# GpSimd's operations in the second MLP, issued in pieces of 256 columns

## The diff under test

Five helpers of GpSimd issue their `tensor_tensor` in several pieces of 256 columns (`KP`) in place of one operation of 512, 768 or 1024 columns. The semaphore is still raised once, by the last piece. Arithmetic, order and waits stay; the weight sums (`weight_sums`) had 256 columns already.

```diff
             def weight_lows(n, half):
                 pool.wait_ge(wp_hi_ready[half], 2 * n + 1)
-                nc.gpsimd.tensor_tensor(wp_lo[half][:, 0:3 * KP], part(half, 0, 3),
-                                        wp_hi[half][:, 0:3 * KP].bitcast(F32), ALU.subtract).then_inc(wp_ready[half], 1)
+                for i in range(3):
+                    cols = slice(i * KP, (i + 1) * KP)
+                    last = nc.gpsimd.tensor_tensor(wp_lo[half][:, cols], part(half, i),
+                                                   wp_hi[half][:, cols].bitcast(F32), ALU.subtract)
+                last.then_inc(wp_ready[half], 1)
                 pool.wait_ge(wp_hi_ready[half], 2 * n + 2)
-                nc.gpsimd.tensor_tensor(wp_lo[half][:, 3 * KP:], s_of_part(0, 4),
-                                        wp_hi[half][:, 3 * KP:].bitcast(F32), ALU.subtract).then_inc(wp_ready[half], 1)
+                for i in range(4):
+                    cols = slice((3 + i) * KP, (4 + i) * KP)
+                    last = nc.gpsimd.tensor_tensor(wp_lo[half][:, cols], s_of_part(i),
+                                                   wp_hi[half][:, cols].bitcast(F32), ALU.subtract)
+                last.then_inc(wp_ready[half], 1)
 
             def out_weight_low(n):
                 pool.wait_ge(wo_hi_ready, n + 1)
-                nc.gpsimd.tensor_tensor(wo_lo[:, n % 2, :, :].rearrange("p f d -> p (f d)"), stage2[:, 2, :],
-                                        wo_hi[:, n % 2, :, :].rearrange("p f d -> p (f d)").bitcast(F32),
-                                        ALU.subtract).then_inc(wo_ready, 1)
+                for i in range(4):
+                    cols = slice(i % 2 * KP, i % 2 * KP + KP)
+                    last = nc.gpsimd.tensor_tensor(wo_lo[:, n % 2, i // 2, cols], stage2[:, 2, i * KP:(i + 1) * KP],
+                                                   wo_hi[:, n % 2, i // 2, cols].bitcast(F32), ALU.subtract)
+                last.then_inc(wo_ready, 1)
 
             def gate_product(n, at, tile, sig):
 
                 pool.wait_ge(sig_ready, 4 * n + at + 1)
-                nc.gpsimd.tensor_tensor(sg[:, sig, :], c_of[0][:, tile, :], sg[:, sig, :],
-                                        ALU.mult).then_inc(t_ready, 1)
+                for cols in (slice(0, KP), slice(KP, TB)):
+                    last = nc.gpsimd.tensor_tensor(sg[:, sig, cols], c_of[0][:, tile, cols], sg[:, sig, cols], ALU.mult)
+                last.then_inc(t_ready, 1)
 
             def x_part_sum(to, first, second, op):
-                nc.gpsimd.tensor_tensor(to, first, second, op).then_inc(xt_ready, 1)
+                for k in range(2):
+                    for cols in (slice(0, KP), slice(KP, TB)):
+                        last = nc.gpsimd.tensor_tensor(to[:, k, cols], first[:, k, cols], second[:, k, cols], op)
+                last.then_inc(xt_ready, 1)
```

## What the kernel has to compute

```python
def _moe2_ref(x, w_gate, w_val, w_out):      # x 3072x512, w_gate and w_val 512x1536, w_out 1536x512
    g = x @ w_gate
    silu = g * (1.0 / (1.0 + np.exp(-g)))
    val = x @ w_val
    return silu * val @ w_out

def reference(...):
    x = _attn_ref(q, k, v, mem_k, mem_v)      # 4 x 8 heads x 768 x 64, reshaped to 3072x512
    x = _moe_ref(x, w_in, w_out, s, b)        # first MLP: s * relu(x @ w_in)**2 + b, then @ w_out
    return _moe2_ref(x, w_gate, w_val, w_out)
```

## Baseline

| What | Before |
|---|---|
| time, median of 3 runs | 1211.25 us (1210.82 to 1212.82) |
| profiled execution: its own time, its span | 1213.96 us, 1212.1 us |
| busy in the whole span: PE, DVE, ACT, POOL | 96%, 56%, 40%, 40% |
| PE busy, 655 to 790 us (pass 1) | 131.77 of 135 us |
| PE busy, 790 to 840 us (to pass 2) | 42.33 of 50 us, granted clock 0.90 |
| PE busy, 840 to 980 us (pass 2) | 139.15 of 140 us |
| PE busy, 980 to 1030 us (to pass 3) | 43.43 of 50 us, granted clock 0.93 |
| PE busy, 1030 to 1195 us (pass 3) | 165.00 of 165 us |
| POOL busy, 1030 to 1195 us | 109.31 of 165 us, 80 instructions |

### One profiled run, no edit

The page is one execution under the profiler, slowest core; times in us unless marked ns, Lnnn a source line. Parts: engine busy times, 40 slices in busy tenths (PEclk is TensorE's granted clock), DMA queues, the critical chain, the costliest instruction groups (busy, mean ns, idle before and its releaser), DMA issues.

```text
span 1212.1 us, 16538 instructions
## 1 busy us (share of the span) xinstructions
PE 1163.6 (96%) x6408; PEld 948.1 (78%) x6408; DVE 679.0 (56%) x883; ACT 480.6 (40%) x729; POOL 485.2 (40%) x344
## 2 busy tenths in 40 slices
PE   4899999999999999999997999997999997999998
PEld 3688888888888888888886788776888876888887
DVE  5444443444343434342264777776777779777775
ACT  3455443443353344444454333344333333333331
POOL 4454000000000000010238777868777786777761
PEclk8899999999999999999998999998999998999999
DMA  8344111121121121110202311111231112311101
GB/s 236 97 122 137 69 40 35 49 92 35 36 71 47 58 70 36 45 57 35 87 1 88 122 52 53 52 53 54 90 123 56 59 40 68 105 53 52 53 18 70
DMA packets 28588, 82.26 MB, mean 68 GB/s; under 512 B 3296, under 2 KB 3680, under 8 KB 27744
## 3 DMA queue, kind: packets, MB, share of 16 engines
q1 hardware_dynamic: 27648, 74.92, 19.7%
q10 hardware_dynamic: 864, 6.29, 1.3%
HBM read 68.62 MB, written 12.58 MB: 67 GB/s over the span
## 4 chain that ended last, share of the span: by engine, by line
PE 87%; issue 4%; POOL 3%; DVE 2%; ACT 2%; DMA 1%; SPq 0%; DVEq 0%; POOLq 0%; ACTq 0%
PE ps L594 8%; PE ps L597 8%; PE ps L596 8%; PE ps L548 7%; PE ps L523 7%; PE ps L525 7%; PE ps L524 7%; PE ps L549 7%; PE ps L550 7%; PE ps L613 5%; PE ps L615 5%; PE ps L614 5%; PE ps L516 2%; PE ps L504 2%; PE ps L491 1%
## 5 line engine op out<-in xcount | busy, mean ns | idle before, releaser
L412 POOL TENSOR_TENSOR s_part<-stage 128x256 f32<-128x256 f32 x36 | 39.7, 1102 | 421.2 <-DMA stage<-w 418.8
L956 DVE TENSOR_TENSOR c_half<-ps,c_half 128x512 f32<-128x512 f32 x180 | 123.7, 687 | 76.0 <-PE ps L597 45.1
L913 DVE TENSOR_SCALAR hid<-hid,sb_col 128x512 f32<-128x512 f32 x96 | 55.6, 579 | 197.4 <-ACT hid L735 197.4
L548 PE MATMUL ps<-hid_hi,w_hi 128*128 128x512 f32 x384 | 154.5, 402 | 3.9 <-DVE hid_lo L921 3.9
L523 PE MATMUL ps<-x_hi,w_hi 128*128 128x512 f32 x384 | 153.4, 399 | 1.5 <-DVE x_lo L880 1.5
L549 PE MATMUL ps<-hid_lo,w_hi 128*128 128x512 f32 x384 | 150.8, 393 | 0.0
L525 PE MATMUL ps<-x_hi,w_lo 128*128 128x512 f32 x384 | 150.6, 392 | 0.0
L524 PE MATMUL ps<-x_lo,w_hi 128*128 128x512 f32 x384 | 150.4, 392 | 0.0
L550 PE MATMUL ps<-hid_hi,w_lo 128*128 128x512 f32 x384 | 150.3, 391 | 0.0
L733 ACT ACTIVATE hid<-ps 128x512 f32<-128x512 f32 x96 | 57.2, 596 | 196.6 <-PE ps L525 196.6
L613 PE MATMUL ps<-wo_hi,m_hi 128*128 128x512 f32 x288 | 113.7, 395 | 9.1 <-DVE m_lo L977 9.1
(11 more groups left out here) (99 smaller groups left out, 2230.0 us busy)
## 6 DMA issues: line engine op xcount, KB each, us to landing
stage<-w SPq DMA_DIRECT2D x54, 512.0 KB, 3.6
stage<-w SPq DMA_DIRECT2D x32, 256.0 KB, 2.7
k_sb<-k_t SPq DMA_DIRECT2D x20, 384.0 KB, 3.4
v_sb<-v_t SPq DMA_DIRECT2D x20, 384.0 KB, 3.4
x_scratch<-y_sb ACTq DMA_DIRECT2D x6, 1024.0 KB, 3.9
x_in<-x_scratch SPq DMA_DIRECT2D x6, 1024.0 KB, 7.7
out<-acc SPq DMA_DIRECT2D x24, 256.0 KB, 2.0
q_sb<-q_t SPq DMA_DIRECT2D x20, 256.0 KB, 2.7
```

What stands on the lines that cost most here:

```text
L548: nc.tensor.matmul(y_ps[d], hi, hid_hi[:, f % 4, :], start=(f == 0), stop=False)
```

## Forecast, written ahead of the run

TensorE was taken to bound steady stretches, with waits movable at pass changes. Gains of 4 us in last-but-one steps and perhaps 0.5 us per pass change, less about 0.7 us at the start, gave about 4 us: 1207 us, 1201 to 1212.

## On the chip

Change in run time: +1.1%.

| What | Before | With the change |
|---|---|---|
| time, median of 4 runs each | 1211.03 us (1209.63 to 1212.82) | 1224.24 us (1223.63 to 1225.99) |
| ratio, 95% interval | | 1.0107 (1.0091 to 1.0122) |
| profiled execution: its own time, its span | 1213.96, 1212.1 us | 1223.71, 1221.9 us |
| busy: DVE, POOL | 679.0, 485.2 us | 632.6, 558.9 us |

The kernel became 1.07% slower. VectorE is busy 46 us less, GpSimd 74 us more. The profiled executions differ by 9.75 us, less than the medians (13.21 us): the one of the kernel before lies 2.9 us over its median. The lines have moved: the gate product L439 is now L448, the low part of the output weights L432 is L440 (L432 is now the low part of a half's last four weight parts), the early and late sums of x L443 are L454, VectorE's low part of the hidden layer L977 is L989, and the ScalarE copy L794, which opens a step, is L806.

The account below looks back on a forecast made before the run.

Parts of the forecast that it names:

- About 3 us more GpSimd work in a step of 30 us, where it has 10 us to spare.: Second MLP, every step: added instructions cost GpSimd about 3 us, free in the steady stretches.
- Against pieces VectorE should wait for at most one.: VectorE's low part of the hidden layer: waits some 0.4 us on average for GpSimd, not up to 2.4.
- out of the chain to the output products: Last-but-one step of passes 1 and 2: two to three waits of about 2 us removed, gaining 4 us.
- At the pass change itself near nothing.: Pass changes: VectorE about 1.3 us earlier, GpSimd's last sum 0.6 us longer; perhaps 0.5 us gained each time.
- The way to a slower kernel that the prediction named: Three changes: VectorE between pieces of the last x sum, TensorE's copy 2 us later; about 1216 us; slower 0.12.
- the case that it ends slower: Three changes: copy for TensorE 2 us later, part of it at the lower clock; about 1216 us; slower 0.12.

## Looking back

### Why the prediction was wrong

The main cause: the pieces made GpSimd late in the last-but-one step of passes 1 and 2, where it had only 0.69 us to spare. There it works without a gap from the low parts of the gate weights over those of the output weights and two sums of x for the next pass to the weight sums for the next step. A ScalarE cast needs the last of these sums, and behind the cast, in ScalarE's order, stands a copy that TensorE waits for. The pieces made this chain 2.69 us longer (16.50 to 19.19 us); the cast waited 4.70 us for the last sum, TensorE waited 3.37 us for the copy, and its matmuls then ran at half clock for some 4 us. The two steps became 3.70 and 4.95 us longer (31.46 to 35.16 us, and 31.45 to 36.40). With the old whole operations put back in these two steps alone the kernel took 1215.76 us in place of 1224.24; with the pieces in these two steps alone it took 1219.39 where the kernel before, run along with it, took 1212.11.

Point by point:

- **"About 3 us more GpSimd work in a step of 30 us, where it has 10 us to spare."** The step that failed is what the prediction made of this: its sum has only a gain for the last-but-one steps, and no term for the added work there. In the ordinary steps the work was free, as it said: GpSimd was busy 3.4 us more in each (85.44 us in four steps of pass 3 before, 99.22 after), and they took 29.93 us before and 29.92 after. But the spare time was read from pass 3, which has no sums of x for a next pass. In the last-but-one step of passes 1 and 2, two operations of 1024 columns, 5.6 us in that stretch, come on top, and GpSimd had no idle time from the last gate product to the last weight sum. The number to read was the gap between the end of GpSimd's last weight sum (786.80 us) and the start of the ScalarE cast that needs it (787.49 us).
- **How the chain grew by 2.69 us.** Where nothing held them, four pieces followed each other in 2.80 us and a whole operation of 1024 columns in 2.35; three pieces in 2.10 us and one of 768 columns in 1.80. For the five operations of the chain that makes 13.30 us in place of 11.20. So 2.1 us are the added instructions, about 0.15 us each. The four weight sums take 2.91 us when nothing holds them. What is left is time held up by VectorE, 2.39 us before and 2.98 after: 0.6 us. A delay of 2.1 us by added work, at the head of the same chain and with whole operations, gave 33.13 us for the step (31.46 before; 33.55 with the pieces in these steps alone, at full clock) and 1215.84 us, so added time without pieces makes a good part of the loss. In that run VectorE's held operations had a share too, so the split of 2.1 to 0.6 rests on the timeline and is not shown by a run of its own.
- **"Against pieces VectorE should wait for at most one."** Right. The first low part of the hidden layer in each step, which had been held most, took 732 ns on average after the change; it had taken 2043. The longest of any low part of the hidden layer was 1.26 us, where it had been 2.67. The Trainium skill's page "GPSIMD Engine Reference", section "Key points", says that GpSimd shares its SBUF interfaces with VectorE and that VectorE's instructions with two SBUF inputs contend with it. The traces agree: VectorE's sums with a PSUM input took 0.68 to 0.69 us whatever GpSimd did, and only those with two SBUF inputs were held.
- **Waits of about 2 us "out of the chain to the output products", 4 us in all.** The waits were taken out, and nothing came of it. VectorE's last low part in this step started 2.6 us earlier (11.0 us after VectorE's product of the value half in place of 13.7). But another chain, GpSimd's, had only 0.69 us to spare, and now it was the later one. The gain was also sized too large. TensorE's waits of 2.9 us for the low part lie at the changes of pass; at the end of the two last-but-one steps they were of 0.8 and 0.9 us before the change (first 780 to 800 us, then 975 to 995):

```profile
PE ps L613 <- DVE m_lo L977: 0.8, 1, 0.8
PE ps L613 <- DVE m_lo L977: 0.9, 1, 0.9
```

These steps were 1.5 us longer than a steady one (31.46 and 29.93 us), so about 3 us in both is an estimate of the most that could be gained there.
- **"At the pass change itself near nothing."** Right in size: from the gate weights' low parts to the last weight sum GpSimd took 24.34 us before and 24.31 after at the first change, and the two changes took 41.35 and 40.18 us before, 40.73 and 41.23 after. TensorE's wait for the copy did grow there, from 3.9 and 2.7 to 6.2 us each, but its waits for low parts shrank; with the two last-but-one steps whole again these waits of 6.2 us stayed, and the changes took 41.19 and 40.60 us. The way to a slower kernel that the prediction named, VectorE getting in between the pieces of the last sum of x, was not the one: with the late sums of x whole again the kernel took 1224.39 us.
- **The clock was missing from the sum.** The prediction had the lower clock only in the case that it ends slower, at the changes of pass. After the 3.37 us wait TensorE's matmuls took 0.43 us and not 0.23 for some 4 us, and the granted clock was 0.83 from 790 to 800 us, where it was 1.00 before the change. Behind the second wait it was 0.66 from 986 to 996 us. The late sum explains 2.1 us of each of the two longer steps (2.8 us later, less 0.7 to spare); they grew by 3.70 and 4.95, so about 1.6 and 2.8 us are left for the half clock. With the pieces in these two steps alone, where the matmuls fell to half clock behind the second wait and not behind the first, the steps took 36.46 and 33.55 us: 2.9 us between them.
- **What stays open.** With the two steps whole again the kernel was still 0.26% (0.10 to 0.43%) over the kernel before. The first step of the second MLP was 1.6 us longer after the change, and its start has more GpSimd instructions too, but no run takes these alone, and with the two steps whole the first step was 0.4 us longer in an execution of 1213.53 us, 2.2 us under the median of that kernel. Pieces in the two steps alone cost less (0.51%) than their removal gave (8.5 us, or 0.8% by the two ratios); in that run's profile the half clock followed one of the two waits and not both, which would account for some 2.9 us, but that is one execution. When a wait of 3.4 us is followed by the half clock is not shown.

### What to carry to other kernels

Spare time of an engine is to be read in the step where it has most to do, as the gap between its last result and the instruction that needs it, and not as an average over a stretch without that work. Cutting operations to let another engine in pays the cost of each instruction (about 0.15 us here for GpSimd) on the engine that is cut; where that engine's queue ends less than the added time before it is needed, the wait only changes its name. It may be better to cut only the one operation that holds the other engine on the critical chain, and to leave the rest whole; no run here tried that.

### What the runs showed of the hardware

- In these traces an operation of VectorE with two SBUF inputs that met a running one of GpSimd ended only after it: before the change one that began at 775.21 us took 2.20 us, beside an operation of GpSimd that ran to 776.85; undisturbed ones took 0.68 to 0.69. Between pieces the two took turns: with the change, four pieces of a late sum took 4.76 us where four undisturbed ones took 2.84, and VectorE's operations with two SBUF inputs in that stretch took 1.11, 1.76, 0.68 and 1.21 us (undisturbed 0.69, 1.21, 0.68 and 0.69).
- Small operations behind GpSimd's whole ones cost even in steady steps: 30.66 us in place of 29.93. There VectorE's low part of the hidden layer took 2.98 us in place of 2.20, beside a whole operation of GpSimd that started 0.8 us later in the step, just after it and not ahead of it. So it matters when an operation starts against the other engine's, besides its length.
- After a wait of 3.4 us TensorE fell to its lower clock in some cases and not in others, and the step that followed took 41.47 us behind a fall and 38.56 without one, in one and the same execution.
